# Attention and two mixtures of experts in one kernel: the attention masks scaled at their base, and made in two parts

**Trace summary.** The page is one execution under the profiler, slowest core; times in us unless marked ns, Lnnn a source line. Parts: engine busy times, 40 slices in busy tenths (PEclk is TensorE's granted clock), DMA queues, the critical chain, the costliest instruction groups (busy, mean ns, idle before and its releaser), DMA issues.

```text
span 911.9 us, 16773 instructions
## 1 busy us (share of the span) xinstructions
PE 751.2 (82%) x5353; PEld 661.4 (73%) x5354; DVE 381.5 (42%) x913; ACT 280.4 (31%) x536; POOL 99.1 (11%) x114
## 2 busy tenths in 40 slices
PE   3999996444444099999999667999999999999993
PEld 2898995334443099999999565887788788888882
DVE  5444443999988000000000382644444462536221
ACT  2455653000000022332222302443344452535210
POOL 2000000000000500000000001222122212122220
PEclk9999997555555589999999857999999999999997
DMA  9700002900000446666660301645264453454211
GB/s 219 206 2 1 1 2 70 407 35 0 0 0 0 163 138 212 230 228 224 244 231 27 110 0 36 214 128 149 57 202 136 138 160 93 127 138 120 53 27 30
DMA packets 63908, 103.91 MB, mean 114 GB/s; under 512 B 22336, under 2 KB 24384, under 8 KB 63872
## 3 DMA queue, kind: packets, MB, share of 16 engines
q1 hardware_dynamic: 54896, 80.05, 26.9%
q0 software_dynamic: 8976, 23.39, 10.0%
HBM read 87.64 MB, written 16.57 MB: 114 GB/s over the span
## 4 chain that ended last, share of the span: by engine, by line
PE 73%; issue 18%; DMA 3%; DVE 2%; POOL 1%; ACT 0%; SPq 0%; DVEq 0%; POOLq 0%; ACTq 0%
PE PS L737 12%; PE PS L739 11%; PE PS L738 11%; PE PS L670 9%; PE PS L659 8%; PE PS L502 4%; PE PS L465 3%; PE PS L482 3%; PE PS L733 3%; DMA XE<-routed_rows 2%; PE PS L717 2%; PE PS L726 1%; PE PS L443 1%; POOL routed_rows L391 1%; PE PS L680 1%
## 5 line engine op out<-in xcount | busy, mean ns | idle before, releaser
L1141 DVE TENSOR_TENSOR WS<-STAGE,WS 128x1024 f32 (+1 forms) x64 | 74.7, 1221 | 232.6 <-ACT WS L872 197.1
L737 PE MATMUL PS<-WS,XH 128*128 128x512 f32 x216 | 89.7, 415 | 3.9 <-DVE XL L1257 2.0
L620 PE MATMUL PS<-OH,arena 128*128 128x8 bf16 x1008 | 39.8, 169 | 61.2 <-DVE arena L1119 59.2
L659 PE MATMUL PS<-XTm,arena 128*128 128x192 f32 x512 | 88.4, 333 | 1.1 <-ACT XTm L855 1.1
L737 PE MATMUL PS<-WS,HH 128*128 128x512 f32 x216 | 88.8, 411 | 0.0
L659 PEld LDWEIGHTS PS<-XTm,arena 128*128 128x128 f32 x512 | 85.8, 195 | 1.3 <-issue 1.3
L739 PE MATMUL PS<-WS,XL 128*128 128x512 f32 x216 | 85.4, 395 | 0.0
L670 PE MATMUL PS<-HTm,arena 128*128 128x192 f32 x512 | 84.8, 327 | 0.5 <-ACT HTm L861 0.5
L738 PE MATMUL PS<-WS,XH 128*128 128x512 f32 x216 | 85.0, 394 | 0.0
L739 PE MATMUL PS<-WS,HL 128*128 128x512 f32 x216 | 84.6, 392 | 0.0
L738 PE MATMUL PS<-WS,HH 128*128 128x512 f32 x216 | 84.4, 391 | 0.0
(11 more groups left out here) (227 smaller groups left out, 1140.7 us busy)
## 6 DMA issues: line engine op xcount, KB each, us to landing
arena<-in_moe_w SPq DMA_DIRECT2D x16, 2048.0 KB, 8.9
STAGE<-in_moe_w SPq DMA_DIRECT2D x128, 256.0 KB, 4.8
XE<-routed_rows SPq DMA_DIRECT2D x8, 390.8 KB, 9.8
arena<-in_v SPq DMA_DIRECT2D x12, 256.0 KB, 6.4
out<-YO POOLq DMA_DIRECT2D x1, 3072.0 KB, 20.3
first_mixture<-YR POOLq DMA_DIRECT2D x16, 192.0 KB, 4.4
arena<-in_q SPq DMA_DIRECT2D x2, 1024.0 KB, 7.7
arena<-in_k SPq DMA_DIRECT2D x2, 1024.0 KB, 8.5
```

Of the source, the lines that this page charges most:

```text
L620: ins = pe.matmul(PS[:, 6, u * E:(u + 1) * E], CMP[:, t, u * P:(u + 1) * P], OH[:, t, :], start=False, stop=(t == NT - 1 and u == NT - 1), ...
L659: ins = pe.matmul(PS[:, 2 + f % 2, 0:CAP], W1[:, pp, c, f * P:(f + 1) * P], XTm[:, c, :], start=(c == 0), stop=(c == KD - 1))
L737: pe.matmul(acc, high, w_high, start=first, stop=False)
L1141: dve.tensor_tensor(part(1), STAGE[:, slot].rearrange("p o w f -> p (o w) f"), part(0).bitcast(F32), ALU.subtract)\
```

**Timings so far.**

| | us |
|---|---|
| median of 3 runs | 911.54 |
| lowest and highest | 909.22, 921.75 |
| profiled execution | 913.54 |
| its span, first to last instruction | 911.9 |

**Computes.**

```python
scores = scale * np.matmul(q, k.transpose(0, 1, 3, 2))
pos = np.arange(S)
is_sink = pos[None, :] < int(n_sink)
rel = pos[:, None] - pos[None, :]
in_window = (rel >= 0) & (rel < int(window))
keep = is_sink | in_window
scores = np.where(keep, scores, -1000000000.0)
...
x = attention(q, k, v)              # rows of tokens
x = _moe_ref(x, **moe)              # relu(x @ w1[e]) @ w2[e], capacity 192
out = _moe2_ref(x, **moe2)          # top 2 of logits + softplus * noise
```

**Modification.** The clearing of all masks is taken out. `near` is made by one fused operation in place of two. The two base masks `sink` and `near` are scaled by (x - 1) * 3.0e38 where they are made, and the scaling over all six tiles is taken out. Of the six tiles, the two of t = 0 are made before the first unit. The two of t = 1 are made after the maskings of units 2 and 3, and the two of t = 2 after those of units 4 and 5, each ahead of what else VectorE does in that step of its loop. The wide form is not touched.

```diff
-            link(dve.memset(MASKN[:], 0.0))
             dve.wait_ge(sm["lims_in"], 32)
...
                 built(dve.tensor_scalar(both, rel, lims[:, 1:2], None, ALU.is_lt))
-                built(dve.tensor_scalar(near, rel, 0.0, None, ALU.is_ge))
-                built(dve.tensor_tensor(near, near, both, ALU.mult))
                 built(dve.tensor_scalar(sink, key, lims[:, 0:1], None, ALU.is_lt))
-                for h in range(2):
+                built(dve.scalar_tensor_tensor(out=near, in0=rel, scalar=0.0, in1=both, op0=ALU.is_ge, op1=ALU.mult))
+                built(dve.tensor_scalar(sink, sink, -1.0, BIG, ALU.add, ALU.mult))
+                built(dve.tensor_scalar(near, near, -1.0, BIG, ALU.add, ALU.mult))
+
+                def mask_of(t, h):
                     prev, own, far = [slice(c, c + w) for c, w in ((PREV[h], P), (PREV[h] + P, P), (FAR[h], SINK))]
-                    built(dve.tensor_tensor(MASKN[:, h, 0, own], near[:, P:2 * P], sink, ALU.max))
-                    built(dve.tensor_tensor(MASKN[:, h, 1, prev], near[:, 0:P], sink, ALU.max))
-                    built(dve.tensor_copy(MASKN[:, h, 1, own], near[:, P:2 * P]))
-                    built(dve.tensor_copy(MASKN[:, h, 2, prev.start:own.stop], near))
-                    built(dve.tensor_copy(MASKN[:, h, 2, far], sink[:, 0:SINK]))
-                allm = MASKN.rearrange("p h t n -> p (h t n)")
-                built(dve.tensor_scalar(allm, allm, -1.0, BIG, ALU.add, ALU.mult))
+                    if t == 0:
+                        built(dve.tensor_tensor(MASKN[:, h, 0, own], near[:, P:2 * P], sink, ALU.max))
+                    if t == 1:
+                        built(dve.tensor_tensor(MASKN[:, h, 1, prev], near[:, 0:P], sink, ALU.max))
+                        built(dve.tensor_copy(MASKN[:, h, 1, own], near[:, P:2 * P]))
+                    if t == 2:
+                        built(dve.tensor_copy(MASKN[:, h, 2, prev.start:own.stop], near))
+                        built(dve.tensor_copy(MASKN[:, h, 2, far], sink[:, 0:SINK]))
+
+                mask_of(0, 0)
+                mask_of(0, 1)
...
                         masked(i, 0)
                         masked(i, 1)
+                    if i in (2, 3):
+                        mask_of(1, i - 2)
+                    if i in (4, 5):
+                        mask_of(2, i - 4)
```

**After the run.** The edit saved 0.69% of the run time.

The changed kernel takes 909.0 us in the median of 22 runs (905.22 to 920.01); the kernel before, beside it on the same chips, 912.44 in 22 (909.22 to 922.75). The ratio is 0.9931, with a 95% interval of 0.9903 to 0.9959. Each of the two kernels has five runs that lie 7.5 us and more above its others (918.89 and more, 921.75 and more). The ratio leaves out the long runs of the changed kernel but not those of the kernel before, since its bound lies 1.5% above the fastest run of each, and so it makes the gain look too large. Without the long runs of either the means are 907.85 and 911.83 us: 4.0 us less, with an interval of 1.2 us to either side, a ratio of 0.9956. The medians of all runs differ by 3.4 us. The forecast was 908.4 us, 3.1 us or 0.3% less.

A forecast was written before the change was run, and what follows sets the result against it. VectorE alone, building masks from 8.87 to 14.59 us, was taken as the path. Steps of 0.39 + 0.33 + 0.46 + 0.27 + 0.32 + 0.85 = 2.62 us replace 5.72, so 911.54 - 3.1 = 908.4 us; range 903.8 to 915.

The forecast's parts named there:

- The sum on the path: VectorE from first mask operation to first masking: 2.62 us instead of 5.72, so first masking at 11.49, 3.10 us earlier.
- The fused operation: Comparison and product on 256 columns for the near mask: 0.46 us, as the plain product, with bounds 0.32 and 0.92.
- The small scaling: Scaling of the 128-column sink mask on VectorE's path: 0.27 us, as the 128-column copy, at most 0.33.
- The clearing at nothing: Removing the 1.50 us clearing ahead of the masks is worth 0, hidden by the wait for the limits' DMA.
- The moved masks hidden: The 2.26 us of mask operations moved after units 2 to 5 fit VectorE's idle time: cost 0.
- V not next: V for the first value products lands by 13.8 us and is wanted at 14.7, so it does not bound.
- The start moves the end: Everything later hangs on attention, so a start earlier by x moves the end by x: 3.1 us.
- The clock: TensorE's rise from half to full clock, at about 34 us, was assumed to move along with the work.
- rivals 1 to 3: Clock's rise stays at 34 us (gain 1.7, chance 0.16), comes earlier (gain 4.4, 0.07), or is postponed (914.6 us, 0.07).
- Rival 2: TensorE's clock rises earlier than the work does, its starting idle gap being shorter: gain 4.4 us, 907.1; chance 0.07.
- the sign that the prediction gave for it: For rival 2: TensorE's scores line already at 0.63 us in the chain before 28 us.

The follow-up runs named there:

- the last kernel: The changed kernel with constant matmuls and the clearing of the masks kept at the very start; median 902.13 us, against 902.1 without the clearing.
- the common ground: Four kernels given constant matmuls at the front, in the wait and in the first eight units; changed kernel 902.1 us, kernel before 905.67.
- constant matmuls: TensorE multiplies constants, result unread, before the first scores and in its wait for the first masking; in the changed kernel 900.87 us, ratio 0.9883.
- all first: The changed kernel with all six mask tiles made before the first unit, nothing deferred; median 911.82 us, ratio 1.0012 to the kernel before.
- two clearings: The changed kernel with two mask clearings put ahead of the first mask operation; median 912.03 us, ratio 0.9963 to the kernel before.
- moved masks three times: The changed kernel with each of the eight moved mask operations done three times; median 919.34 us, ratio 1.0067 to the kernel before.

**Why the prediction held.**

- **The sum on the path.** Worked out: first masking at 11.49 us, 3.10 earlier. Measured: 11.46, 3.13. The fused operation took 0.43 us at 256 columns, what the plain product took the earlier trace rows. By the rule of the Trainium skill (Vector Engine (DVE) Microarchitecture Reference, "7. Points that are easy to get wrong") it would have been about 0.7, by the prediction's estimate, and the trace does not agree with that. The small scaling took 0.23, what the copy that it was taken from took. TensorE's idle time before its second scores came out at 1.44 us, with 1.5 forecast.
- **The clearing at nothing.** Shown by the last kernel, to about 1 us: 902.13 against 902.1 us.
- **The moved masks hidden.** Right for the plain kernel: unit 7's scores start 12.37 us after the first masking, and 12.35 in the kernel before. The threefold ones cost 1.0 us in the chain for 4.5 added. The cover is TensorE's half clock, though, which the prediction did not say: with TensorE at full clock, 0.56 of the 2.26 us come to the path.
- **V not next.** Right: in the changed kernel TensorE has no wait for V in attention.
- **The start moves the end.** By 4.0 ± 1.2 us in the plain kernels and 3.6 ± 0.8 on the common ground, for 3.1 by the sum, or 2.6 at full clock.
- **The clock.** The forecast assumed that the rise moves along with the work; rivals 1 to 3 had it fixed, earlier, or late, with 0.30 together. What the runs show is none of these as a rule: in seven profiles of kernels without constant matmuls it came between 10.6 and 38.5 us after the first masking, and in two profiles of one kernel 24 us apart. In four of the seven (the changed kernel, all first, two clearings, moved masks three times) it came 14.2 to 15.2 us after it, and in the kernel before at 10.6 and 19.5, so with so few profiles a small shift by the change is not excluded. The share of long runs shows none: 11 of 34 in the changed kernel, 31 of 109 in the kernel before. The price per us was taken as 0.44 and measured 0.47 to 0.49. Rival 2 describes the profile beside the result (4.9 us earlier, 2.3 gained), and the sign that the prediction gave for it was there, 0.63 us in the chain before 28 us (at 26.93), while the chain behind the rise was shifted by far more than the 3.1 forecast. But that was luck of the execution: the kernel before had its rise even earlier in its second profile. So this sign, read in one profile, could not decide between the forecast and rival 2. The Trainium skill (TensorE: Matmul & The Clock Gate, "What's actually happening") says that activity is observed in periods that do not start with the kernel, and that the place of the rise therefore varies by 500 ns to either side. A scatter is here too, but one of 24 us, which that does not account for; why the rise comes where it comes stays open.

The ratio of 0.9931 is 6 us, twice the sum, but 2.3 of them are the five long runs that it counts on one side only; without them it is 4.0 ± 1.2. On the common ground the ratio is 902.1 / 905.67 = 0.996, the same as that of the plain kernels without their long runs. The forecast of 908.4 started from the median of three runs; from the 912.44 of 22 the same sum gives 909.3, against the 909.0 measured. The mechanism and the size are borne out, to about 1 us; that the medians agree more closely than that is luck.

**What to carry to other kernels.**

When a span's first microseconds are one engine building constants for all stages, build what the first unit reads and put the rest into that engine's waits; but check the cover at the speed that the other engines will have, not at the one they have while the clock is low. Before you read a gain of a few us from two profiles, find the row at which TensorE's durations halve in each, and take its price out. Where one engine waits at the start anyway, let TensorE multiply constants until its real work is dense: here this was worth more than the change, 6 to 7 us in the kernel before and 0.9868 together with the change, and runs that were 15 us apart came to lie within 5. Where runs fall into two groups, look at how many of each a ratio counts on either side before reading it.

**What was unexpected of the hardware.**

- TensorE worked by its rows without a pause from 11.8 us on and stayed at half clock until 26 us in one execution, and until 50 in another of the same kernel. In the one long run that was profiled (919.69 us) this accounts for most of its length: 11.65 us at the end of attention.
- Ahead of the first recorded change the profiles here wrote a granted clock of 1.00 at half clock too; the durations tell (1.15 or 0.63 us for four records of the scores line).
- At full clock, a pause of TensorE of 1.02 us in one execution, followed by the sparse first units, and one of 3 us in another, came before a fall to half clock that lasted 15 us and more.
